# The last chunk of a fused three-stage kernel: older pairs placed among its gate tiles, six of its own pairs as plain fp32

**Profile.** The page is one execution under the profiler, slowest core; times in us unless marked ns, Lnnn a source line. Parts: engine busy times, 40 slices in busy tenths (PEclk is TensorE's granted clock), DMA queues, the critical chain, the costliest instruction groups (busy, mean ns, idle before and its releaser), DMA issues.

```text
span 1303.5 us, 16768 instructions
## 1 busy us (share of the span) xinstructions
PE 1262.5 (97%) x5456; PEld 1023.5 (79%) x5456; DVE 1252.8 (96%) x1199; ACT 1103.9 (85%) x1278; POOL 661.3 (51%) x337
## 2 busy tenths in 40 slices
PE   6999999999999999999999999999999999999867
PEld 5877888887888878888887888878888887878655
DVE  8799999999999999999999999999999999999998
ACT  6588898988888888898888888888898888889764
POOL 2435456455455546455555555545455545545432
PEclk9999999999999999999999999999999999999988
DMA  8000000000100000000000100000000000000000
GB/s 226 26 1 21 1 13 21 9 24 0 32 0 12 20 8 24 0 18 15 12 20 0 32 0 12 20 8 24 0 22 10 12 21 1 21 1 13 1 13 12
DMA packets 15965, 23.73 MB, mean 18 GB/s; under 512 B 2240, under 2 KB 10048, under 8 KB 15936
## 3 DMA queue, kind: packets, MB, share of 16 engines
q1 hardware_dynamic: 13872, 21.03, 5.7%
q10 hardware_dynamic: 2064, 2.33, 0.7%
HBM read 13.13 MB, written 6.29 MB: 15 GB/s over the span
## 4 chain that ended last, share of the span: by engine, by line
PE 85%; DVE 10%; issue 3%; ACT 2%; DMA 0%; POOL 0%; DVEq 0%; ACTq 0%
PE up_ps L349 10%; PE up_ps L350 10%; PE up_ps L351 10%; PE up_ps L352 10%; PE up_ps L353 10%; PE acc_main L356 7%; PE acc_tail L358 7%; PE acc_main L357 7%; PE acc_main L359 7%; PE acc_tail L360 7%; DVE numer L1406 1%; DVE frac_high L1424 1%; DVE numer L1414 1%; DVE denom L1443 1%; DVE denom L1433 1%
## 5 line engine op out<-in xcount | busy, mean ns | idle before, releaser
L1204 POOL TENSOR_TENSOR frac_low<-denom,seed 128x1024 fp32r<-128x1024 f32 x126 | 379.1, 3010 | 527.8 <-DVE denom L1443 523.9
L1195 POOL TENSOR_TENSOR gated_low<-gated,gated_high 128x512 fp32r<-128x512 f32 x192 | 265.0, 1397 | 96.3 <-ACT gated_high L798 96.3
L349 PE MATMUL up_ps<-x_high,up_high 128*128 128x512 f32 x639 | 253.4, 397 | 16.8 <-DVE denom L1396 13.7
L350 PE MATMUL up_ps<-x_high,up_low 128*128 128x512 f32 x639 | 249.9, 391 | 0.0
L351 PE MATMUL up_ps<-x_low,up_high 128*128 128x512 f32 x639 | 249.8, 391 | 0.0
L352 PE MATMUL up_ps<-x_tail_high,up_tail 128*128 128x512 f32 x639 | 249.8, 391 | 0.0
L353 PE MATMUL up_ps<-x_tail_low,up_tail 128*128 128x512 f32 x639 | 249.6, 391 | 0.0
L818 ACT ACTIVATE numer<-up_ps,coef 128x1024 f32<-128x1024 f32 x128 | 154.2, 1206 | 35.5 <-PE up_ps L353 33.0
L827 ACT ACTIVATE up_ps<-up_ps 128x1024 f32<-128x1024 f32 x128 | 129.3, 1010 | 57.6 <-DVE numer L1414 55.8
L1406 DVE TENSOR_TENSOR numer<-up_ps,numer 128x1024 f32<-128x1024 f32 x128 | 156.2, 1221 | 21.9 <-ACT seed L809 18.7
L1424 DVE SCALAR_TENSOR_TENSOR frac_high<-numer,coef,seed 128x1024 fp32r<-128x1024 f32 x128 | 171.3, 1339 | 1.3 <-ACT seed L848 1.3
(11 more groups left out here) (99 smaller groups left out, 2268.9 us busy)
## 6 DMA issues: line engine op xcount, KB each, us to landing
x_raw<-x_chunks SPq DMA_DIRECT2D x16, 393.0 KB, 3.1
tail_twice<-conv SPq DMA_DIRECT2D x60, 64.0 KB, 2.0
out_chunks<-out_main SPq DMA_DIRECT2D x15, 256.0 KB, 2.0
out_chunks<-tail_part SPq DMA_DIRECT2D x16, 128.0 KB, 2.3
numer<-w_out SPq DMA_DIRECT2D x1, 1536.0 KB, 9.7
seed<-w_out ACTq DMA_DIRECT2D x1, 1152.0 KB, 11.3
denom<-w_in SPq DMA_DIRECT2D x2, 512.0 KB, 5.0
denom<-w_gate SPq DMA_DIRECT2D x1, 576.0 KB, 5.3
```

Of the source, the lines that this page charges most:

```text
L349: nc.tensor.matmul(acc, up_high[:, cols], x["high"][:], start=True, stop=False)
L350: nc.tensor.matmul(acc, up_low[:, cols], x["high"][:], start=False, stop=False)
L1195: nc.gpsimd.tensor_tensor(gated_low[:, b], gated[:, b], gated_high[:, b], ALU.subtract).then_inc(gated_low_done, 1)
L1204: nc.gpsimd.tensor_tensor(ring(frac_low, j, 2, LOW_RING), ring(denom, j), ring(seed, j), ALU.mult).then_inc(frac_low_done, 1)
```

**Timings so far.**

| what | before |
|---|---|
| median of 3 runs | 1305.85 us (1305.84 to 1306.91) |
| the profiled execution, its own time | 1305.35 us |
| its span | 1303.5 us |
| PE busy | 1262.5 us, 97% |
| DVE busy | 1252.8 us, 96% |
| ACT busy | 1103.9 us, 85% |
| POOL busy | 661.3 us, 51% |
| mean granted PE clock | 0.993 |

**Computes.**

```python
# 1: causal depthwise convolution, 7 taps, softmax of the taps per head
x = einsum('hk,bskhg->bshg', softmax(weight), unfold(x))
# 2: gated layer, d_ff = 1536
x = (sigmoid(x @ w_gate) * (x @ w_val)) @ w_out
# 3: rational layer, d_ff = 2048
h = x @ w_in
P = a[0] + a[1]*h + a[2]*h**2 + a[3]*h**3
Q = 1.0 + abs(b[0])*abs(h) + abs(b[1])*h**2
out = (P / (Q + 1e-6)) @ w_out2
```

**Patch.** In the last chunk the orders of all four engines are rewritten. Pairs 113 and 114 of 128 go up in window 1 of chunk 15, 115 to 117 in window 2 and 118 to 120 in window 3, where before each of windows 1 to 3 had two and two came after (the third of a window stands between its gate and val tiles). The down matmuls of late(-6) move ahead of those of gated window 3.

Pairs 1 to 6 of the last chunk, late(1) to late(6), are no longer split. Their fraction is computed by the seed, one Newton step and one product, and goes down as plain fp32 against the unsplit w_out2, loaded again into `gated` and `conv`, which are free by then: two matmuls for a tile instead of five. ACT takes on a pass (raise_denominator), POOL's low_fraction becomes unity, and DVE has inverse and whole_fraction where it had high_fraction, product and rest. late(7) stays split. The output's main part is copied by DVE and stored by the sync engine's queue.

```diff
+WHOLE = (1,2,3,4,5,6)
 OWN_WINDOWS = {
...
+    (15, 1): ([113, 114], ["h", "h", "gate", "gate", "gate", "val", "val", "val"],
+             [2, 0, 2, 3, 2, 3, 2, 3]),
+    (15, 2): ([115, 116, 117], ["h", "h", "gate", "gate", "gate", "h", "val", "val", "val"],
+             [0, 2, 0, 1, 0, 2, 1, 0, 1]),
+    (15, 3): ([118, 119, 120], ["h", "h", "gate", "gate", "gate", "h", "val", "val", "val"],
+             [0, 2, 0, 1, 0, 2, 1, 0, 1]),
+    (16, 0): ([], [],
+             []),
...
+            for n in WHOLE:
+                rows = w_out2[2 * n * P:2 * (n + 1) * P, :]
+                sp.dma_start(whole_down2(n), rows.rearrange("(t p) n -> p t n", p=P)).then_inc(whole_in, 16)
...
+            def down_whole(i, w, p):
+                count, j = pair_of(i, w, p)
+                n = j // 2
+                if n == WHOLE[0]:
+                    pe.wait_ge(whole_in, 16 * len(WHOLE))
+                pe.wait_ge(whole_done, whole(n))
+                for a in range(2):
+                    weights, frac = whole_down2(n)[:, a], ring(numer, j + a, 1)
+                    nc.tensor.matmul(acc2_main[:], weights[:, 0:P], frac, start=False, stop=False)
+                    nc.tensor.matmul(acc2_tail[0:tail], weights[:, P:d_model], frac,
+                                     start=False, stop=False).then_inc(down2_done, 1)
...
+            def slope_minus(i, w, p):
+
+                count, j = pair_of(i, w, p)
+                act.wait_ge(soft_act, 3)
+                act.wait_ge(h_ready, 2 * count)
+                act.wait_ge(*numer_read(count - RING))
+                nc.scalar.activation(ring(numer, j), pair_banks(i, w, p), ACT.Identity, bias=minus_a[:, 2:3],
+                                     scale=minus_a[:, 3:4]).then_inc(slope_done, 1)
...
+            def raise_denominator(i, w, p):
+
+                count, j = pair_of(i, w, p)
+                act.wait_ge(denom_done, count)
+                den = ring(denom, j)
+                nc.scalar.activation(den, den, ACT.Identity, bias=1.0 + RATIONAL_EPS).then_inc(raised_done, 1)
...
+            def unity(i, w, p):
+
+                count, j = pair_of(i, w, p)
+                pool.wait_ge(seed_done, count)
+                den = ring(denom, j)
+                nc.gpsimd.tensor_tensor(den, den, ring(seed, j), ALU.mult).then_inc(unity_done, 1)
...
+            def inverse(i, w, p):
+
+                _, j = pair_of(i, w, p)
+                dve.wait_ge(unity_done, whole(j // 2))
+                nc.vector.scalar_tensor_tensor(ring(seed, j), ring(denom, j), 2.0, ring(seed, j),
+                                               ALU.subtract, ALU.mult).then_inc(inverse_done, 1)
+
+            def whole_fraction(i, w, p):
+
+                count, j = pair_of(i, w, p)
+                dve.wait_ge(soft_act, 3)
+                dve.wait_ge(inverse_done, whole(j // 2))
+                dve.wait_ge(numer_done, count)
+                nc.vector.scalar_tensor_tensor(ring(numer, j), ring(numer, j),
+                                               minus_a[:, 0:1], ring(seed, j),
+                                               ALU.add, ALU.mult).then_inc(whole_done, 1)
```

PE's order behind the gated tiles, before and after:

```diff
             down_gated(chunks - 1, 3, 0)
             down_gated(chunks - 1, 3, 1)
             down_gated(chunks - 1, 3, 2)
-            down_fraction(*late(-6))
             down_fraction(*late(-5))
             up_h(*late(0))
+            up_h(*late(1))
             down_fraction(*late(-4))
-            up_h(*late(1))
+            down_fraction(*late(-3))
             up_h(*late(2))
-            down_fraction(*late(-3))
             down_fraction(*late(-2))
             up_h(*late(3))
             down_fraction(*late(-1))
             up_h(*late(4))
+            down_fraction(*late(0))
             up_h(*late(5))
-            down_fraction(*late(0))
-            down_fraction(*late(1))
+            down_whole(*late(1))
             up_h(*late(6))
-            down_fraction(*late(2))
+            down_whole(*late(2))
             up_h(*late(7))
-            down_fraction(*late(3))
-            down_fraction(*late(4))
-            down_fraction(*late(5))
-            down_last(*late(6))
+            down_whole(*late(3))
+            down_whole(*late(4))
+            down_whole(*late(5))
+            down_whole(*late(6))
             down_last(*late(7))
```

More of the change, by code:

```diff
@@ L30 @@
 LOW_RING = 2
-LAST_PAIRS = 2
 UP_BANKS = 4
@@ L170, in late, with whole, parted, numer_read @@
             return chunks + place // pairs2, place % pairs2 // 2, place % 2
+        def whole(n):
+            return WHOLE.index(n) + 1
+        def parted(count):
+            if not isinstance(count, int):
+                return count
+            return count - sum(1 for n in WHOLE if n < count - (chunks - 1) * pairs2)
+        def numer_read(count):
+            n = count - 1 - (chunks - 1) * pairs2 if isinstance(count, int) else None
+            return (down2_done, 2 * count) if n in WHOLE else (rest_done, parted(count))
+        def seed_read(count):
+            n = count - 1 - (chunks - 1) * pairs2 if isinstance(count, int) else None
+            return (whole_done, whole(n)) if n in WHOLE else (frac_low_done, parted(count))
         def before(i, w, windows):
@@ L1050, in _ @@
             log(*late(-10))
+            copy_x1_part(chunks - 1)
+            log(*late(-9))
+            exp(*late(-10))
+            exp(*late(-9))
             sigmoid_table()
             sigmoid(chunks - 1, 0, 0)
-            copy_x1_part(chunks - 1)
+            round_x1_tail(chunks - 1)
             sigmoid(chunks - 1, 0, 1)
@@ L1098, in _ @@
[L1098 to L1106, removed]
+            copy_out_tail(chunks - 1)
+            slope(*late(-4))
+            round_gated(chunks - 1, 2, 0)
+            magnitude(*late(-4))
+            round_gated(chunks - 1, 2, 1)
@@ L1107, in _ @@
+            copy_out_main(chunks - 1)
+            slope(*late(-3))
+            square(*late(-4))
+            magnitude(*late(-3))
+            round_gated(chunks - 1, 2, 2)
+            log_table()
+            log(*late(-4))
+            exp(*late(-4))
             square(*late(-3))
-            log(*late(-4))
-            exp(*late(-5))
+            magnitude(*late(-2))
+            slope(*late(-2))
+            log(*late(-3))
+            exp(*late(-3))
             sigmoid_table()
             sigmoid(chunks - 1, 3, 0)
+            square(*late(-2))
@@ L1112, in _ @@
             sigmoid(chunks - 1, 3, 1)
             sigmoid(chunks - 1, 3, 2)
+            log_table()
+            log(*late(-2))
+            slope(*late(-1))
             round_gated(chunks - 1, 3, 0)
[L1115 to L1119, removed]
+            magnitude(*late(-1))
             round_gated(chunks - 1, 3, 1)
-            exp(*late(-3))
             round_gated(chunks - 1, 3, 2)
-            square(*late(-2))
@@ L1124, in _ @@
-            magnitude(*late(-1))
-            slope(*late(-1))
+            exp(*late(-2))
+            square(*late(-1))
             copy_x1_part(chunks)
             round_x1_main(chunks)
-            log(*late(-2))
-            exp(*late(-2))
+            log(*late(-1))
             round_x1_tail(chunks)
-            square(*late(-1))
+            exp(*late(-1))
+            slope(*late(0))
             magnitude(*late(0))
-            slope(*late(0))
-            log(*late(-1))
-            exp(*late(-1))
+            slope_minus(*late(1))
@@ L1136, in _ @@
+            magnitude(*late(1))
             square(*late(0))
-            magnitude(*late(1))
-            slope(*late(1))
             log(*late(0))
             exp(*late(0))
-            slope(*late(2))
+            square(*late(1))
             magnitude(*late(2))
-            square(*late(1))
-            log(*late(1))
-            exp(*late(1))
[L1146 to L1150, removed]
+            slope_minus(*late(2))
@@ L1151, in _ @@
+            raise_denominator(*late(1))
+            log_raised(*late(1))
+            square(*late(2))
+            slope_minus(*late(3))
+            magnitude(*late(3))
+            exp(*late(1))
             copy_out_tail(chunks)
-            slope(*late(4))
+            copy_out_main(chunks)
+            raise_denominator(*late(2))
             square(*late(3))
             magnitude(*late(4))
-            copy_out_main(chunks)
-            log(*late(3))
+            log_raised(*late(2))
+            slope_minus(*late(4))
@@ L1157, in _ @@
+            exp(*late(2))
+            raise_denominator(*late(3))
+            magnitude(*late(5))
+            log_raised(*late(3))
+            square(*late(4))
             exp(*late(3))
-            slope(*late(5))
-            magnitude(*late(5))
-            square(*late(4))
+            slope_minus(*late(5))
+            raise_denominator(*late(4))
+            log_raised(*late(4))
+            exp(*late(4))
             square(*late(5))
-            log(*late(4))
-            exp(*late(4))
@@ L1696, in _ @@
-            rest(*late(-6))
```

(11 more changed lines are left out.)

277 lines of the change are left out of this document (141 added, 136 removed), and 3 rows, old and new, of the table OWN_WINDOWS.

**Forecast.** DVE was taken to bound the kernel behind the last gated tile. Gains of 8.3 and 1.5 us less losses of 4 and 0.5 us made 5.3 us; forecast 1301.0 us, range 1296.5 to 1305.5.

**After the run.** Change in run time: -0.17%.

The kernel after takes 1304.02 us (median of 20 runs, 1301.58 to 1305.75), the kernel before in the same rounds 1306.57 us (20 runs, 1304.72 to 1307.88). The ratio is 0.9983, with a 95% interval of 0.9977 to 0.9989: faster by 0.17%, about 2.2 to 2.6 us. Forecast were 1301.0 us and a gain of some 5 us.

What follows compares the result with a forecast made beforehand.

Steps and rivals of the forecast that it cites:

- seven DVE operations saved: Behind x1: one DVE operation less in each of six pairs, and last_low of pair 6, at 1.19 us: 8.3 us gained.
- pairs moved ahead: Ahead of x1: pairs moved up fill part of DVE's 4.7 us of idle time from 1190 to 1226 us: 1.5 us gained.
- a longer way to each fraction: Pairs 4, 5 and 6: added ACT pass and POOL product between denominator and inverse lose 1.3 us three times, 4 us.
- 0.5 us at the end: At the kernel's end: main now comes behind the whole sum, 0.5 us lost.
- A plain fp32 matmul may take 1.0 us: PE behind 1226 us: each of the 24 fp32 matmuls may take about 1.0 us; no row prices one.
- the slower way: Behind 1226 us: fp32 matmuls take 1.4 us at a lowered clock, 10 us of PE on the path, about 1311 us; slower 0.10.

Runs made afterwards that it cites:

- Three further versions of it: The fp32 pairs alone with whole_fraction of pair 5 behind cubic of pair 7, without raise_denominator, or with ten filler matmuls between pairs 5 and 6: 0.9968, 0.9972, 0.9968.
- one gap of DVE's order filled: whole_fraction of pair 5 put behind quadratic and cubic of pair 7: in the change 1302.76 us, 0.9971; in the fp32 pairs alone 1301.92 us, 0.9968.

**Why the prediction was wrong in size.**

The direction was right and the size was not: about 5 us were forecast and 2.2 to 2.6 us measured (1304.02 us against 1306.57, ratio 0.9983). The forecast was a sum: 8.3 us for seven DVE operations saved and 1.5 us for pairs moved ahead, less 4 us for a longer way to each fraction and 0.5 us at the end.

**The main cause.** The gain comes from the six pairs of the last chunk that go down as plain fp32; the reordering ahead of them, which was to add 1.5 us, added nothing and probably took some back. With the fp32 pairs alone, the gate windows left as they were, the kernel took 1302.86 us, ratio 0.9966 (0.9952 to 0.9979), 3.6 us under the kernel before, where the other three terms of the forecast sum up to 3.8 us. Three further versions of it lay between 0.9968 and 0.9972. With the reordering alone it took 1306.97 us, ratio 1.0001 (0.9992 to 1.0010). The whole change has 0.9983 (0.9977 to 0.9989) and, run again, 0.9985.

**The step that failed: pairs pulled ahead of x1 fill DVE's idle time there, worth 1.5 us.** No run shows a gain from it. x1, the input of the last chunk's third stage, came 5.2 us later (86.2 instead of 81.0 us behind the down matmuls of the last gated window of the chunk before), against four DVE operations, 4.8 us, fewer behind it (the prediction counted three). DVE's idle time ahead of 1226 us stayed what it was (4.2 us of 36, before 4.7). And behind x1 the older operations no longer covered the up tiles of the first own pairs: two new waits, 0.24 and 0.80 us. In the profiled executions that sums up to a loss of 1.4 us; the ratios of the change and of the fp32 pairs alone are 2 us apart, with intervals that just overlap. With one gap of DVE's order filled in both, they don't differ (0.9971 and 0.9968). So the term lies between nothing and -2 us.

The idle time was read as room on DVE. But PE stood beside it all but full: before the change it idled 1.3 us of the 80.9 us up to x1. Of the 5.2 us, 2.8 are more work on PE, most of it ten down matmuls that moved ahead with the pairs, and 2.5 are more idle time of PE, mostly waits for tiles that ACT or DVE had still to read. In the changed kernel no engine's work alone sets x1: shortening six DVE operations of 1.2 us to a few columns, leaving out 24 matmuls (5.4 us of PE), both, or taking 4.8 us of ACT's busy time out of the stretch moved x1 by 1.4 us at most. That points to a chain through the queues of four engines, which was argued and not shown.

**Seven DVE operations saved, 8.3 us.** Right in number. From x1 to the last sum the kernel with the fp32 pairs alone and one gap filled takes 73.6 us against 78.1 before, 4.5 us less. The difference to 8.3 us: 1.8 us of waits more (2.8 against 1.0), 0.6 us for the output copy, now on DVE, 0.3 us more of waiting for the last matmuls, and about 1 us because an operation that reads what the one ahead of it wrote starts 1.31 us behind it instead of 1.14 to 1.20.

**4 us lost to the longer way between denominator and inverse.** Too much, and wrong in cause. The waits behind x1 that are not those of the moved pairs sum up to 3.75 and 2.94 us in two executions of the change, and 1.0 us of such waits was there before, so 2 to 2.7 us were lost; that the whole term for the fp32 pairs came out near 3.8 us is luck, since the end and the operations that follow each other cost more than was put down. Only 0.7 to 0.9 us were waits for POOL, most of the rest waits for ACT's squares. Leaving the added ACT pass out changed the time by nothing that can be measured (ratio 0.9972 against 0.9966).

**0.5 us at the end.** Nearer 1 us: 0.6 for the copy and 0.3 of waiting.

**A plain fp32 matmul may take 1.0 us.** It takes 1.03 us, so PE ended just at the bound, and the slower way did not come about. The clock was not foreseen: before, PE had idle time and ran at the lower clock level for 17 us of the last 50; with more work it held the upper level nearly throughout (granted clock 0.98 instead of 0.88), and the matmuls that stayed became cheaper. Half of the fp32 matmuls left out, 12.4 us of PE, gave 2 us.

**What stays open.** What exactly spaces the windows ahead of x1, and why the reordering costs nothing alone and up to 2 us together with the fp32 pairs. Two parts of it were put back one at a time, and both times the kernel was slower. With the logs of two older pairs behind the sigmoids again it took 1307.48 us: two more ACT table loads of 1.28 us, and x1 3.5 us later. With ten down matmuls taken out of a wait of 2.1 us it took 1309.62 us: x1 1.2 us later, and 4.0 us in two DVE instructions that took 2.60 and 3.31 us instead of 0.69 and 1.22, for a reason that no run shows.

**What to carry to other kernels.**

Idle time of a busy engine is room only if its cause is lack of work. Look first at what the engine beside it does in the same stretch: here PE idled 1.3 us of 80.9. Where the idle engine waits on others through in-order queues, more work put ahead can delay the end of the stretch by as much; cut one engine's work there before you move work in. Build the two halves of a double change separately, and mend the order at the seam first: here a seam hid 4 us of one half and 6 us of the other (above all one square behind a neighbour's slope, a wait of 3.8 us), and before it was mended both halves looked no better than the kernel before. A dearer instruction on an engine with slack can cost little: the 24 plain fp32 matmuls kept PE busy 10 us longer in the last stretch, and leaving out half of them gave 2 us.

**What the runs showed of the hardware.**

A plain fp32 matmul of 512 columns takes 1.03 us, 4.5 times an fp32r one at 0.227 us, with 64 or 128 columns of weights alike.

The granted clock of PE fell to the lower of its two levels for spells of 3.4 us or twice that, mostly behind idle time of 1 to 2 us, but not each time: behind the same wait of 1.8 us at 1256 us one execution of the change has a spell and another has none. A spell on a pair of fp32 downs cost 1.6 us. In some executions of several kernels, the change among them, a spell at 86 to 91 us, far ahead of anything that was edited, moved everything behind it by 1.0 to 1.4 us. Times of one kernel came in steps (1302.0, 1303.6, 1304.6, 1305.7 us for the change); the lowest went with a mean granted clock of 0.998 or 0.999, the highest with 0.995 or 0.996, so the spells are the likely reason.

A few DVE instructions took 0.6 to 2.1 us more than the same line takes otherwise: 2.60 instead of 0.69 us, 3.31 and 3.28 instead of 1.22, 1.90 instead of 1.28 in the kernel before (at 1286.82 us). Each of them overlapped a product on POOL and ended 0.5 to 1.1 us behind it; most DVE instructions beside a POOL product are not longer. The cause is open.

A switch of ACT's function table took 1.28 us, and the next activation started 0.02 us behind it; the one ahead had ended 0.02 us before the load. The Trainium skill (ScalarE: Activation LUTs, What ACT_TABLE_LOAD costs) gives about 1283 ns for the load and 1380 ns more for a drain. The trace agrees with the first number and shows no room for the second here.
